# The q rows of a cluster mask written by ScalarE in place of VectorE, from the fifth head on

## What was changed

For heads 4 to 15 the two copies of the q rows (32 x 384 each, PSUM to `op_a`, times minus 2^100) are made by ScalarE right behind its two copies of the k rows, after the exponentials of the head's first unit. VectorE's copies of these heads, which stood behind its row maxima of the first unit, are gone. Heads 0 to 3 stay as they were.

```diff
@@ scalar engine @@
+                def put_mask_q(m):
+                    act.activation(mask_rows(m, Q_SIDE)[:, 0:HS], masks(m, 0, 0), ACT.Copy, scale=-BIG)
+                    act.activation(mask_rows(m, Q_SIDE)[:, HS:S], masks(m, 1, 0), ACT.Copy, scale=-BIG).then_inc(mask_q_put, 1)
...
                     exp(g)
                     if n >= 2 and s == 0 and n + 2 < N:
                         put_mask_k(n + 2)
+                        put_mask_q(n + 2)
@@ vector engine @@
-                def put_mask_q(m):
-                    dve.wait_ge(onehot_turned, m + 1)
-                    at_least(dve, s_made, (m - 2) * U)
-                    dve.tensor_scalar(mask_rows(m, Q_SIDE)[:, 0:HS], masks(m, 0, 0), -BIG, None, ALU.mult)
-                    dve.tensor_scalar(mask_rows(m, Q_SIDE)[:, HS:S], masks(m, 1, 0), -BIG, None, ALU.mult).then_inc(mask_q_put, 1)
...
-                    if s == 0 and n + 2 < N:
-                        put_mask_q(n + 2)
```

## The program it belongs to

```python
q_assign = np.argmax(np.einsum('bhsd,hcd->bhsc', q_n, c_n), axis=-1)
k_assign = np.argmax(np.einsum('bhsd,hcd->bhsc', k_n, c_n), axis=-1)
mask = q_assign[:, :, :, None] == k_assign[:, :, None, :]
scores = np.where(mask, scale * np.matmul(q, k.transpose(0, 1, 3, 2)), -1e9)
attn = np.exp(scores - np.max(scores, axis=-1, keepdims=True))
attn = attn / (np.sum(attn, axis=-1, keepdims=True) + 1e-09)
attn_out = np.matmul(attn, v)
h = x @ w_in            # x: attn_out, 1536 x 512
x = (np.maximum(h, 0) + alpha * np.minimum(h, 0)) @ w_out
h = x @ w_in2
out = ((a0 + a1*h + a2*h**2 + a3*h**3) / (1 + |b0|*|h| + |b1|*h**2 + 1e-6)) @ w_out2
```

## The kernel as it stood

| what | before |
|---|---|
| time, median of 3 runs | 773.89 us (773.85 to 774.31) |
| profiled execution, its own time | 774.15 us |
| its span | 772.3 us |
| TensorE busy | 764.5 us, 99% |
| VectorE busy | 535.4 us, 69% |
| ScalarE busy | 465.2 us, 60% |
| GpSimd busy | 294.4 us, 38% |
| chain that ended last | TensorE 96%, VectorE 3%, issue 1% |

### Profiler output for the unedited kernel

The page is one execution under the profiler, slowest core; times in us unless marked ns, Lnnn a source line. Parts: engine busy times, 40 slices in busy tenths (PEclk is TensorE's granted clock), DMA queues, the critical chain, the costliest instruction groups (busy, mean ns, idle before and its releaser), DMA issues.

```text
span 772.3 us, 11285 instructions
## 1 busy us (share of the span) xinstructions
PE 764.5 (99%) x3750; PEld 659.7 (85%) x3750; DVE 535.4 (69%) x800; ACT 465.2 (60%) x722; POOL 294.4 (38%) x330
## 2 busy tenths in 40 slices
PE   8999999999999999999999999999999999999998
PEld 5898999999999888888888888888888888888886
DVE  6788878878875544353343534379988798879886
ACT  4776777878887110121111332388988888888886
POOL 7886988988883798000000355420000000000000
PEclk9999999999999999999999999999999999999999
DMA  8645374473422333000000243310000100010001
GB/s 246 182 118 152 106 201 128 120 198 107 109 81 76 92 94 109 1 0 0 0 0 0 69 123 95 96 29 1 0 2 1 54 0 0 0 54 1 1 0 55
DMA packets 30312, 52.16 MB, mean 68 GB/s; under 512 B 9182, under 2 KB 11323, under 8 KB 30267
## 3 DMA queue, kind: packets, MB, share of 16 engines
q1 hardware_dynamic: 30266, 51.59, 23.6%
HBM read 29.40 MB, written 3.19 MB: 42 GB/s over the span
## 4 chain that ended last, share of the span: by engine, by line
PE 96%; DVE 3%; issue 1%; ACT 0%; DVEq 0%
PE ps L218 34%; PE ps L1298 17%; PE ps L1284 17%; PE ps L787 5%; PE ps L864 4%; PE ps L872 4%; PE ps L865 4%; PE ps L820 4%; PE ps L833 4%; PE ps L745 2%; DVE row_max L1135 1%; PE ps L885 1%; DVE eq L1124 1%; PE ps L765 0%; DVE probs_lo L416 0%
## 5 line engine op out<-in xcount | busy, mean ns | idle before, releaser
L224 ACT ACTIVATE g_hi<-g_f_corr 128x512 fp32r<-128x512 f32 x95 | 60.1, 632 | 206.4 <-PE ps L1284 189.1
L228 DVE TENSOR_TENSOR g_lo<-g_f_corr,g_hi 128x512 fp32r<-128x512 f32 x95 | 68.5, 721 | 78.5 <-ACT g_hi L224 78.5
L1003 ACT ACTIVATE probs_hi<-ps 128x768 fp32r<-128x768 f32 x96 | 78.0, 813 | 50.5 <-PE ps L833 49.8
L1135 DVE TENSOR_REDUCE row_max<-ps 128x1 fp32r<-128x768 f32 x96 | 90.8, 948 | 22.4 <-PE ps L787 22.0
L218 PE MATMUL ps<-x_hi,w_hi_b 128*128 (+1 forms) x264 | 102.7, 389 | 0.0
L218 PE MATMUL ps<-x_lo,w_hi_b 128*128 (+1 forms) x264 | 102.7, 389 | 0.0
L218 PE MATMUL ps<-x_hi,w_lo_b 128*128 (+1 forms) x264 | 102.7, 389 | 0.0
L1531 POOL TENSOR_TENSOR w_lo_b<-stage,w_hi_b 128x512 fp32r<-128x512 f32 x44 | 57.8, 1321 | 45.5 <-ACT w_hi_b L1417 43.7
L236 DVE TENSOR_SCALAR g_f_corr<-ps,alpha_c 128x512 f32<-128x512 f32 x48 | 36.0, 750 | 52.7 <-PE ps L218 52.6
L416 DVE TENSOR_TENSOR probs_lo<-ps,probs_hi 128x768 fp32r<-128x768 f32 x64 | 60.6, 947 | 12.2 <-ACT ps L1006 11.9
L416 POOL TENSOR_TENSOR probs_lo<-probs,probs_hi 128x768 fp32r<-128x768 f32 x32 | 58.8, 1836 | 20.3 <-ACT probs L1006 20.3
(11 more groups left out here) (155 smaller groups left out, 1937.0 us busy)
## 6 DMA issues: line engine op xcount, KB each, us to landing
stage<-in_moe_w_in SPq DMA_DIRECT2D x27, 256.0 KB, 2.6
stage<-in_moe_w_out SPq DMA_DIRECT2D x27, 256.0 KB, 2.7
raw<-in_qk SPq DMA_DIRECT2D x16, 384.0 KB, 3.6
op_a<-head_hi SPq DMA_DIRECT2D x32, 192.0 KB, 3.1
v_raw<-in_v SPq DMA_DIRECT2D x16, 192.0 KB, 2.4
op_b<-head_hi SPq DMA_DIRECT2D x16, 192.0 KB, 2.9
op_b<-head_lo SPq DMA_DIRECT2D x16, 192.0 KB, 3.1
scratch<-spread SPq DMA_DIRECT2D x16, 192.0 KB, 3.6
```

Source lines behind the costliest of these rows:

```text
L224: act.activation(g_hi[:, j % 2], g_f[:, j % 2], ACT.Copy).then_inc(g_hi_made, 1)
L228: dve.tensor_tensor(g_lo[:, j % 2], g_f[:, j % 2], g_hi[:, j % 2].bitcast(F32), ALU.subtract)\
L1003: act.activation(probs_hi[:, g % P_RING], scores(g), ACT.Exp, scale=SCALE).then_inc(exp_hi_made, 1)
L1135: dve.tensor_reduce(row_max[:, t:t + 1], guard_at(m, t), AX.XY, ALU.max).then_inc(guard_taken, 1)
```

## Timing with the edit

Change in run time: +0.14%.

The changed kernel took 775.21 us (median, 774.70 to 775.64), the kernel before 774.08 us beside it (773.83 to 774.62): the ratio is 1.0014, with a 95% interval from 1.0009 to 1.0020. It is slower by 1.13 us, inside the forecast range and inside 0.2%, but the forecast of no change was not met.

A forecast was written before the change was run, and what follows sets the result against it. TensorE was taken to set the time, busy 40.00 of 40.00 us; VectorE's freed time and ScalarE's delay both fall into idle time, so the sum is zero per head: 773.9 us, no change, range 773.2 to 775.3 us.

The forecast's parts named there:

- VectorE's freed 1.1 us per head gains nothing: After the removed copies VectorE idles 1.32 us until TensorE's next guard product; the freed 1.11 us falls there, gaining nothing.
- Two copies more on ScalarE take 0.97 us: Behind ScalarE's k copies: two q copies with their gaps, estimated from its own mask copies of 0.48 us.
- The later exponentials are caught by idle time of ScalarE: Second unit's exponentials move back 0.97 us; ScalarE's 1.50 us idle before the third unit's exponential ends the delay.
- The q mask is ready 0.28 us before TensorE needs it: Mask finished at about 114.10, before the weight load of the head's first probability product at 114.38; 0.28 us to spare.
- The way to slower: Copies or their semaphore about 0.5 us late, TensorE waits some 0.2 us in 12 heads: about 776.3 us; slower 0.12.
- A gain could come only from the first heads: First heads of the loop, where TensorE at times waits for VectorE; given little; faster by over 0.2%: 0.07.

## Afterwards

### Why the time rose by 1.1 us where no change was forecast

The main cause is one wait in one head. Where head 15's mask is written, TensorE came to its first probability product before ScalarE had finished the moved copies, and stood 1.04 us longer than before (1.30 us against 0.26 us in front of the weight load); the kernel lost 1.13 us. With the mask of this one head put back on VectorE the kernel took 774.42 us beside 774.25 us of the kernel before, with the other 11 heads left as changed.

The forecast was 773.9 us with a range up to 775.3 us. Its sum had nothing for this wait. That the measured 775.21 us still lies in the range, by 0.09 us, is owed to the width of the range and not to the sum.

Point by point:

- *VectorE's freed 1.1 us per head gains nothing, since it waits for TensorE there.* Right. Its idle time before the next row maximum grew from 1.32 to 2.48 us in the head that was read, and TensorE, busy for 40.00 of 40.00 us from 140 to 180 us, didn't move.
- *Two copies more on ScalarE take 0.97 us.* Right: 0.48 us each with starts 0.49 us apart, 0.97 us from the first start to the last end. The Trainium skill, page "ScalarE: Activation LUTs", section "What ACT_TABLE_LOAD costs", gives 186 ns plus 0.833 ns per element for an instruction with immediate scale and bias, measured on 128 rows, which makes an estimate of 506 ns at 384 elements, and says that ACTIVATE instructions back to back overlap by about 93 ns. The trace has 478 to 483 ns for one of 32 rows, and between these copies no overlap. The two exponentials of a unit do overlap, by 0.10 us (0.81 us long, 0.71 us apart).
- *The later exponentials are caught by idle time of ScalarE.* Right. Before the third unit 0.50 of 1.50 us were left. From 82 to 210 us the changed kernel fell no further behind the kernel before (0.07 us at either end). With TensorE's empty place filled by products that take 1.26 us on the chain and whose result nobody reads, the kernel lost 1.03 us on the kernel before beside it, no more than the changed one without them (1.13), so nothing else was waiting behind ScalarE.
- *The q mask is ready 0.28 us before TensorE needs it, in each of 12 heads.* This is the step that failed. It was read in one head from the middle and multiplied by 12. It holds there (the copy ended at 114.19, the weight load began at 114.45, 0.26 us) and no wait shows in eleven heads: nine have 0.26 to 0.27 us, the first two 0.91 and 0.98 us. In the last of the twelve TensorE's order is another: the product for the similarities of the head three further on, 12 matrix instructions that take 1.26 us on the chain, falls away because no such head is left. It stands between the scores and the probability product, and it was the cover. Without it 0.28 us to spare become 0.98 us too late by this sum; with the 0.2 us that pass between the copy's end and a weight load that waits for it, about 1.2 us. The trace has 1.30 us, of which 0.26 us were there before the change.
- *The way to slower: TensorE waits about 0.2 us in each of 12 heads.* That TensorE would wait for the copies at this product was right, the distribution wrong: nothing in eleven heads and 1.0 us in one. The reason given, that the copies come about 0.5 us later than reckoned, did not come true: they took the 0.97 us that were reckoned. With half of that head's copies put back on VectorE the wait was 0.51 us and the kernel took 774.82 us beside 774.42 us, so the loss goes by the number of copies that stand ahead of it on ScalarE.
- *A gain could come only from the first heads.* None came: at 82 us the changed kernel was 0.07 us behind.

Another warning could have been read before: in that last head TensorE already waited 0.26 us for the masks, with the k copies ending at 212.94 and the q copies at 212.90. The two engines wrote the two sides at the same time. From the first start to the last end the four copies took 1.16 us on two engines (from 211.78 us) and 1.97 us in a row on one, and here that time was already on the path.

Not settled: with head 15 alone, or heads 14 and 15 alone, on ScalarE the kernels took 775.86 and 776.04 us, about 0.6 us more than the wait accounts for. Their last output transfers landed after 2.5 and 2.6 us in place of 2.0, which put 0.7 us on the end of the span. In these two alone an 8 KB packet of the instruction queue (q14 in the profile) falls among those transfers; whether it is the cause, and why it falls there, stays open.

### What to carry to other kernels

When a slack read in one pass of a pipeline is small, look at the first and the last passes before multiplying it: work for later passes drops out there, and what it covered comes to light. Copies that run side by side on two engines can be a shorter wait than the same copies in a row on one (here 1.16 against 1.97 us), whichever engine is less busy. A busy total that falls by 12.8 us on an engine that was waiting anyway is worth nothing.

### What was not expected of the hardware

A copy of 32 x 384 from PSUM took 0.48 us on ScalarE and 0.55 to 0.56 us on VectorE. Where TensorE's weight load waited for the last mask copy, it began 0.19 us after the end of that copy before the change, 0.23 us after it and 0.22 us with half the copies. In the nine heads of the middle 0.26 us lie between the copy's end and the load. If such a load needs the 0.2 us there too, their margin is not 0.28 us but some 0.05 us, an estimate; it was still enough.
